# Rows of 132 elements in place of 128 for the stationary blocks of w_in's parts, in a kernel of attention and two MLPs

### What does this kernel compute?

```python
def _attn_ref(q, k, v, tau):                       # q, k, v: (2, 6080, 256)
    qn = q / (np.linalg.norm(q, axis=1, keepdims=True) + 1e-06)
    kn = k / (np.linalg.norm(k, axis=1, keepdims=True) + 1e-06)
    s = kn.transpose(0, 2, 1) @ qn / tau
    s = s - s.max(-1, keepdims=True)
    a = np.exp(s)
    a /= a.sum(-1, keepdims=True) + 1e-09
    return (v @ a).astype(np.float32)

def _moe_ref(x, w_in, w_out):                      # x: (12160, 256), w_in: (256, 2048), w_out: (2048, 256)
    h = x @ w_in
    r = np.maximum(h, 0.0)
    g = r * r
    return (g @ w_out).astype(np.float32)

x = _attn_ref(q, k, v, tau).reshape(12160, 256)
x = _moe_ref(x, moe_w_in, moe_w_out)
out = _moe_ref(x, moe2_w_in, moe2_w_out)           # _moe2_ref is the same function
```

### Which lines change?

Each block of 128 elements in `wsh` and `wsl` lies in a row of 132 elements (528 bytes), so block number n of a tensor begins at 528 n bytes from its start in place of 512 n. The matmuls read the first 128 elements of each row; the four others are not used. `w_raw`, which shares the space of `wsl` early in the kernel, grows with it, and `skew_end` fills up so that the tensors behind lie 2048 bytes further than before. The two writers, `split_w` on ScalarE and on VectorE, write (and VectorE also reads) rows of 128 with gaps of 4, where they wrote 896 elements in one run.

```diff
+    SKEW = P + 4
...
-        wsh = sb("wsh", [P, QUADS, M * P], f32r)
+        wsh = sb("wsh", [P, QUADS, M, SKEW], f32r)
         with ExitStack() as early:
-            w_raw = sb("w_raw", [P, QUADS, M * P], scope=early)
-        wsl = sb("wsl", [P, QUADS, M * P], f32r)
+            w_raw = sb("w_raw", [P, QUADS, M * SKEW], scope=early)
+        wsl = sb("wsl", [P, QUADS, M, SKEW], f32r)
+        skew_end = sb("skew_end", [P, 64])
...
             def product(m, ps, Q, first):
                 u, c = divmod(Q, QUADS)
                 n = width(u)
-                cols = slice(m * P, (m + 1) * P)
+                wh, wl = wsh[:, c, m, 0:P], wsl[:, c, m, 0:P]
                 ah, al = xh[u % 2][:, m, 0:n], xl[u % 2][:, m, 0:n]
-                nc.tensor.matmul(ps[:, 0:n], wsh[:, c, cols], ah, start=first, stop=False, skip_group_check=not first)
-                nc.tensor.matmul(ps[:, 0:n], wsh[:, c, cols], al, start=False, stop=False, skip_group_check=not first)
-                return nc.tensor.matmul(ps[:, 0:n], wsl[:, c, cols], ah, start=False, stop=True,
+                nc.tensor.matmul(ps[:, 0:n], wh, ah, start=first, stop=False, skip_group_check=not first)
+                nc.tensor.matmul(ps[:, 0:n], wh, al, start=False, stop=False, skip_group_check=not first)
+                return nc.tensor.matmul(ps[:, 0:n], wl, ah, start=False, stop=True,
                                         skip_group_check=not first)
...
-                copy(wsh[:, c, :], wst[:, 0:M, :].rearrange("p m x -> p (m x)")).then_inc(w_hi, 1)
+                copy(wsh[:, c, :, 0:P], wst[:, 0:M, :]).then_inc(w_hi, 1)
...
-                low(wsl[:, c, :], wst[:, 0:M, :].rearrange("p m x -> p (m x)"), wsh[:, c, :]).then_inc(w_lo, 1)
+                low(wsl[:, c, :, 0:P], wst[:, 0:M, :], wsh[:, c, :, 0:P]).then_inc(w_lo, 1)
```

### Where does the old version spend its time?

The page is one execution under the profiler, slowest core; times in us unless marked ns, Lnnn a source line. Parts: engine busy times, 40 slices in busy tenths (PEclk is TensorE's granted clock), DMA queues, the critical chain, the costliest instruction groups (busy, mean ns, idle before and its releaser), DMA issues.

```text
span 2088.2 us, 26112 instructions
## 1 busy us (share of the span) xinstructions
PE 2068.0 (99%) x9276; PEld 1725.2 (83%) x9276; DVE 1599.6 (77%) x2441; ACT 1194.6 (57%) x2059; POOL 1.7 (0%) x8
## 2 busy tenths in 40 slices
PE   9999999999999999999999999999999999999998
PEld 7778888888888888888888788888888888888887
DVE  5798888877778777777778877777777777777765
ACT  4666666555565555555556655555555555555554
POOL 0000000000000000000000000000000000000000
PEclk9999999999999999999999999999999999999999
DMA  9402021210202101011102011011011010110111
GB/s 323 110 19 71 31 71 51 58 30 11 56 25 41 31 11 41 24 17 30 42 9 90 21 41 41 1 41 38 3 41 31 9 41 4 38 41 1 40 21 20
DMA packets 223987, 86.90 MB, mean 42 GB/s; under 512 B 193488, under 2 KB 212944, under 8 KB 221296
## 3 DMA queue, kind: packets, MB, share of 16 engines
q1 hardware_dynamic: 219888, 84.73, 15.7%
q10 hardware_dynamic: 3968, 0.49, 0.2%
HBM read 60.29 MB, written 24.90 MB: 41 GB/s over the span
## 4 chain that ended last, share of the span: by engine, by line
PE 94%; DVE 4%; issue 1%; ACT 1%; DMA 0%; DVEq 0%; SPq 0%; ACTq 0%
PE bank L404 16%; PE bank L406 16%; PE bank L405 16%; PE bank L395 14%; PE bank L397 14%; PE bank L396 14%; PE bank L587 2%; PE bank L558 1%; DVE gl L883 1%; DVE g_sb L910 1%; DVE wsl L883 0%; PE bank L501 0%; PE bank L499 0%; PE bank L497 0%; PE bank L521 0%
## 5 line engine op out<-in xcount | busy, mean ns | idle before, releaser
L404 PE MATMUL bank<-gh,oh 128*128 128x512 f32 (+1 forms) x1536 | 595.6, 388 | 5.1 <-DVE ol L883 4.5
L406 PE MATMUL bank<-gh,ol 128*128 128x512 f32 (+1 forms) x1536 | 595.3, 388 | 0.0
L405 PE MATMUL bank<-gl,oh 128*128 128x512 f32 (+1 forms) x1536 | 595.2, 388 | 0.0
L395 PE MATMUL bank<-xh,wsh 128*128 128x512 f32 (+1 forms) x1344 | 525.6, 391 | 1.6 <-DVE wsl L883 1.0
L396 PE MATMUL bank<-xl,wsh 128*128 128x512 f32 (+1 forms) x1344 | 520.9, 388 | 0.0
L397 PE MATMUL bank<-xh,wsl 128*128 128x512 f32 (+1 forms) x1344 | 520.7, 387 | 0.0
L883 DVE TENSOR_TENSOR gl<-g_sb,gh 128x512 fp32r<-128x512 f32 (+1 forms) x768 | 491.4, 678 | 3.4 <-ACT gh L643 3.3
L643 ACT ACTIVATE gh<-g_sb 128x512 fp32r<-128x512 f32 (+1 forms) x768 | 460.2, 620 | 14.6 <-DVE g_sb L910 14.6
L643 ACT ACTIVATE p_sb<-bank 128x512 f32<-128x512 f32 (+1 forms) x384 | 227.9, 594 | 335.5 <-PE bank L397 335.3
L910 DVE SCALAR_TENSOR_TENSOR g_sb<-g_sb 128x512 f32<-128x512 f32 (+1 forms) x576 | 395.3, 686 | 19.6
L404 PEld LDWEIGHTS bank<-gh,oh 128*128 128x128 f32 x1536 | 288.4, 188 | 65.4 <-issue 7.5
(11 more groups left out here) (98 smaller groups left out, 916.3 us busy)
## 6 DMA issues: line engine op xcount, KB each, us to landing
y_mid<-xf SPq DMA_DIRECT2D x10, 1024.0 KB, 4.8
xf<-y_mid SPq DMA_DIRECT2D x10, 1024.0 KB, 5.4
out<-xf SPq DMA_DIRECT2D x160, 64.0 KB, 2.1
v_sb<-in_v SPq DMA_DIRECT2D x72, 128.0 KB, 3.2
qk<-in_q SPq DMA_DIRECT2D x12, 512.0 KB, 4.6
qk<-in_k SPq DMA_DIRECT2D x12, 512.0 KB, 5.6
w_raw<-in_moe_w_in SPq DMA_DIRECT2D x32, 128.0 KB, 3.9
o_raw<-in_moe_w_out SPq DMA_DIRECT2D x16, 256.0 KB, 3.7
```

The source lines that it names most:

```text
L395: nc.tensor.matmul(ps[:, 0:n], wsh[:, c, cols], ah, start=first, stop=False, skip_group_check=not first)
L404: nc.tensor.matmul(ps, oh[:, half, c, cols], gh[:, g, 0:n], start=first, stop=False)
L405: nc.tensor.matmul(ps, oh[:, half, c, cols], gl[:, g, 0:n], start=False, stop=False)
L406: return nc.tensor.matmul(ps, ol[:, half, c, cols], gh[:, g, 0:n], start=False, stop=last)
```

### How fast was the old version?

| | |
|---|---|
| time, median of 3 runs | 2089.32 us (2088.83 to 2090.36) |
| span of the profiled execution | 2088.2 us |
| PE busy | 2068.0 us, 99% |
| PEld busy (weight loads) | 1725.2 us, 83% |
| DVE busy | 1599.6 us, 77% |
| ACT busy | 1194.6 us, 57% |
| matmuls | 9276 |
| granted TensorE clock, mean | 0.999 |
| chain that ended last | PE 94%, DVE 4%, issue 1%, ACT 1% |

### Did it help?

New time over old: 1.0119, so slower.

The changed kernel takes 2113.94 us (median of 4 runs, 2111.72 to 2114.73) against 2089.47 us before (4 runs): a ratio of 1.0119, 95% interval 1.0106 to 1.0132. The loss is 24.5 us. The span of the profiled execution is 2109.9 us against 2088.2 us, 21.7 us more. The two profiled executions also differ in the clock: between 78 and 90 us the granted clock was 0.86 on average before (37 matmuls in these 12 us) and 1.00 after (43 matmuls), so the span before holds a short stretch at 1.2 GHz that the span after doesn't.

The account below looks back on a forecast made before the run. TensorE was taken to bound the kernel where the change acts. Block addresses 0 us plus at most a few tenths for the splits gave 0 to 0.3 us on 2089.3 us: forecast 2089.4 us, between 2083 and 2098 us.

Parts of the forecast that it names:

- the margin of about 0.04 us hides it: At TensorE's weight loads: each ends about 0.04 us before the next matmul starts, hiding a few ns of change in 188 ns.
- the term of 0 us for the address of the blocks: At the w_in matmuls on TensorE: moving weight blocks off multiples of 512 bytes was to cost 0 us.
- The step is the same after a load of wsh, of wsl, or of oh: In TensorE's steady part: matmuls start 0.22 to 0.23 us apart, whichever of the three tensors the load reads.
- the opposite sign: At TensorE's steps: equal steps neither show nor exclude that weights and moving operand collide today; without collision, 2081 us.
- the no-change case: Whole kernel: time stays within 0.2% of the time before, chance 0.64.
- The rival: At w_in weight loads: offsets not multiples of 512 bytes read more pieces, delaying matmuls; 8 us, 2097 us; slower, chance 0.21.
- 2 ns for each of the 4,032: Delay assumed for each of the 4,032 matmuls with w_in, of 9,276 in all: 8 us, giving 2097 us.
- The opposite case: At TensorE's steps: the shared offset costs time today, and the change removes it, 2081 us; faster by over 0.2%, chance 0.15.
- The writers: 24 splits each on VectorE and ScalarE write gapped rows: at most a few tenths of a microsecond reach the end.

### Why was the prediction wrong?

The measured ratio was 1.0119 (1.0106 to 1.0132), 24.5 us more than before; 2089.4 us with a range of 2083 to 2098 us had been forecast, most likely within 0.2% of the time before.

**The main cause.** The change moved the blocks of weights against the moving operands that TensorE reads beside them. With 512 columns a matmul followed the one before after 226.87 ns on average, and after 230.27 ns with the skewed rows; about 7,090 such steps at 3.4 ns more are 24.1 of the 24.5 us. That it is the place of the one against the other and not the offset of the load is shown by three variants with rows of 128 elements: with the w_in blocks alone 64 bytes behind a multiple of 512 it took 2119.27 us, with the moving operands and what lies behind them 64 bytes further 2108.18 us, and with every tensor 64 bytes further 2091.67 us, against 2089.95 us for the kernel before; the last is no difference clear of noise (ratio 0.9999 to 1.0018). That nothing but TensorE's own work is needed for it is shown by TensorE running alone: 226.7 ns per step aligned, 233.3 ns with the loads 64 bytes off, 231.9 ns with rows of 132 elements.

**The step that failed: "the margin of about 0.04 us hides it", and with it the term of 0 us for the address of the blocks.** The prediction took the recorded load (188 ns, ending about 40 ns before the next matmul starts) for the whole influence of the load. In the changed kernel the load still took 188 ns and still ended 38 ns (median) before the next start, and yet the steps of 512 columns grew by 3.4 ns, 24.1 us in all. The load doesn't only have to be done in time: where it reads, against the moving operand, changes the distance between the starts of the matmuls.

The rows before had something unexplained that the prediction passed over. At the granted clock of 1.00 (2.4 GHz) 512 columns are 213.3 ns if each takes a cycle, as the aligned steps of TensorE alone at 256, 320 and 384 columns bear out (120.0, 146.7 and 173.3 ns, 26.7 ns for each 64 columns); the step was 226.9 ns with no wait, 13.5 ns more. Whether these 13.5 ns are the load's was not tried, and the extra isn't a fixed amount: at 448 and 480 aligned columns it was 15.9 and 16.7 ns, and at 256 columns with the loads 64 bytes off 11.1 ns (a step of 117.8 ns).

**"The step is the same after a load of wsh, of wsl, or of oh" was true and told nothing.** All three were aligned with their moving operands in the same way. Equal values at one setting don't show that the setting has no influence; the prediction said so itself for the opposite sign, and still gave the no-change case the largest chance.

**The rival was named with the right sign and too small a size.** "2 ns for each of the 4,032" would have been 8 us. Its mechanism, a load that reads more pieces because it starts off a multiple of 512 bytes, isn't what the runs show either: with all blocks of w_in 256 bytes off the time was 2090.26 us, and with all of them 16 bytes off 2091.51 us. The steps behind the products grew by about 4 to 5 ns (14.5 us) and, what the rival left out, those behind the matmuls of `down` (the product with w_out), whose operands hadn't changed their offsets, by 2 to 3 ns (9.6 us). With rows of 132 in wsh alone the kernel lost 24 us and in wsl alone 18.5 us, against 24.5 us for both: the disturbance carries over to the matmuls that follow. With each of the eight chunks of weights at an offset of its own, three matmuls of `down` after a product at 128 bytes took 228, 233 and 231 ns before 227 ns returned.

**The opposite case, a collision at the shared offset that the skew would relieve (2081 us, below the prediction's own range), was wrong for 512 columns.** Of sixteen offsets by 16 bytes, 0 is the fastest for TensorE alone, and 256 equals it. Something like it holds for the four units of 480 columns, which the prediction didn't treat: in the kernel before their steps were mostly 212 to 213 and 221 ns in turn, and moving only their moving operands by 48 bytes brought the kernel to 2084.33 us.

**The writers.** As forecast, the splits with gaps cost nothing: 1084 ns on VectorE and 955 ns on ScalarE both before and after. The tensors behind, moved by 2048 bytes alone, left the time at 2089.78 us.

The page "SBUF — State Buffer" of the Trainium skill (section "A bandwidth-pool intuition that's wrong (but worth ruling out)") gives TensorE a second, independent read port for loads of weights. The runs here disagree as far as time is concerned: the step depends on where the load reads relative to the moving operand (226.7 to 234.4 ns with TensorE alone), so in time the two aren't independent for float32r operands; whether it is the ports that tie them isn't shown. Its section "SBUF: two separate sides" has TensorE never wait on another engine's or a DMA's access; that isn't contradicted, since the loss came with them idle.

What stays open: by what mechanism the place acts (the table of sixteen values has a period of 256 bytes, but no simple rule fits the values between), why 16 bytes have a fast and a slow lasting rhythm, and how far the difference of the two places is the whole rule. Moving both by the same amount restored 226.7 ns, but moving one forward wasn't always the same as moving the other back (231.7 against 228.3 ns at 16 bytes), and rows of 132 elements on both sides still took 231.2 ns.

### What carries over to other kernels?

Where TensorE is bound by a stream of load and matmul pairs, read the distance of starts, not durations or the weight load's record, and compare it with columns divided by the clock. The best place found added 13.3 ns to that for 320, 384, 416, 480, 496 and 512 columns; a step well above it is a reason to try the place of weights against moving operands. An even step is no sign that the place doesn't matter: all three loads had the same offset here. For full tiles of 512 float32r columns keep both at the same offset modulo 256 bytes (steps of 512 and 768 bytes from one block of weights to the next kept 226.7 ns; steps of 528 bytes did not, even with the moving operand advancing alike). For other widths scan the place in steps of 16 bytes with a kernel that runs TensorE alone, then confirm it in the kernel, because the rhythm depends on what ran before.

### What did the runs show of the hardware that was not expected?

- The step of a float32r matmul of 512 columns with its own load depends on the relative offset of load and moving operand modulo 256 bytes: 226.7 ns at 0, 228.3 ns at 240, 228.9 ns at 192, 230 to 234.4 ns elsewhere, with nothing in the load's record (188 ns) to show it. These values follow two matmuls of 64 columns and a move of the load.
- The rhythm has a memory: with TensorE alone, at 16 bytes 226 to 227 ns after an aligned stretch and 233.3 ns after two matmuls of 64 columns. In the kernel, everything of w_in at 16 bytes lost only 0.10% (0.00 to 0.19).
- Fewer columns don't always pay: aligned, 504 columns took 226.7 ns like 512. 496 took 223.4 ns aligned and 220.0 ns with the loads 64 bytes off. 480 took 216.7 ns aligned, 213.3 ns with the moving operand 48 or 112 bytes off, and 220.0 ns with it 96 bytes off. 256 took 120.0 ns aligned and 117.8 ns with the loads 64 bytes off.
